# Layer change of a two-layer network: lo parts of the weights on GpSimd, token sums in a place of their own, the sixth weight unit one round later

**Trace summary.** How to read it: one execution, slowest core, us unless ns; L and a number is a source line. 1 busy time by engine, 2 the same in 40 slices (tenths; PEclk the granted TensorE clock), 3 DMA queues, 4 the chain that set the end, 5 groups by cost and what they waited for, 6 DMA issues and landing times.

```text
span 835.2 us, 17138 instructions
## 1 busy us (share of the span) xinstructions
PE 806.5 (97%) x6781; PEld 738.5 (88%) x6781; DVE 543.9 (65%) x1296; ACT 315.6 (38%) x619; POOL 194.2 (23%) x199
## 2 busy tenths in 40 slices
PE   8999999999999999999999999958999999999997
PEld 7899999999999988788878888748989999998997
DVE  8787555555667546554663377757787687677667
ACT  4655333333344342334333334353342342353330
POOL 1000111111112102100110131173463463464110
PEclk9999999999999999999999999978999999999999
DMA  7451111111111201410110311220002001200001
GB/s 291 147 203 49 55 49 49 56 48 50 55 49 52 79 25 49 152 58 2 48 49 14 130 38 38 77 84 29 2 10 76 29 2 38 77 1 25 33 1 59
DMA packets 15394, 49.66 MB, mean 59 GB/s; under 512 B 2224, under 2 KB 5808, under 8 KB 14544
## 3 DMA queue, kind: packets, MB, share of 16 engines
q1 hardware_dynamic: 15248, 48.49, 16.5%
q10 hardware_dynamic: 64, 0.05, 0.0%
HBM read 39.09 MB, written 8.26 MB: 57 GB/s over the span
## 4 chain that ended last, share of the span: by engine, by line
PE 82%; DVE 9%; issue 4%; ACT 3%; POOL 1%; DMA 0%; ACTq 0%; DVEq 0%
PE ps_gv L1542 21%; PE ps_out L1566 16%; PE ps_gv L1548 10%; PE ps_out L1684 4%; PE ps_pair L1684 4%; DVE w_sum L1215 4%; PE ps_out L1656 3%; PE ps_out L1657 3%; PE ps_out L1658 3%; PE ps_gv L1656 2%; PE ps_gv L1658 2%; PE ps_gv L1657 2%; PE ps_pair L1516 1%; ACT w_hi L680 1%; PE ps_pair L1498 1%
## 5 line engine op out<-in xcount | busy, mean ns | idle before, releaser
L1542 PE MATMUL ps_gv<-x_hi,w_hi 128*128 128x384 f32 (+1 forms) x504 | 182.7, 362 | 1.2 <-ACT x_hi L680 1.1
L1542 PE MATMUL ps_gv<-x_hi,w_lo 128*128 128x384 f32 (+1 forms) x504 | 180.5, 358 | 0.0
L1548 PE MATMUL ps_gv<-x_lo,w_hi 128*128 128x384 f32 (+1 forms) x504 | 153.4, 358 | 0.0
L1120 DVE TENSOR_TENSOR h_sb<-act_sb,ps_gv 128x384 f32<-128x384 f32 (+1 forms) x84 | 51.2, 609 | 112.9 <-PE ps_gv L1548 112.9
L680 ACT ACTIVATE h_hi<-h_sb 128x384 fp32r<-128x384 f32 (+1 forms) x84 | 48.0, 571 | 161.2 <-DVE h_sb L1120 160.8
L1542 PEld LDWEIGHTS ps_gv<-x_hi,w_hi 128*128 128x128 f32 x504 | 94.6, 188 | 10.6 <-ACT w_hi L680 1.3
L1542 PEld LDWEIGHTS ps_gv<-x_hi,w_lo 128*128 128x128 f32 x504 | 94.7, 188 | 8.0
L1548 PEld LDWEIGHTS ps_gv<-x_lo,w_hi 128*128 128x128 f32 x504 | 93.3, 188 | 8.8
L729 ACT ACTIVATE act_sb<-ps_gv 128x384 f32<-128x384 f32 (+1 forms) x84 | 45.0, 536 | 130.4 <-PE ps_gv L1548 130.4
L578 POOL TENSOR_TENSOR inbuf<-inbuf,decay 112x512 f32<-112x512 f32 x18 | 23.2, 1290 | 286.9 <-DVE decay L1006 268.4
L1084 DVE TENSOR_TENSOR h_lo<-h_sb,h_hi 128x384 fp32r<-128x384 f32 (+1 forms) x84 | 52.0, 619 | 49.8 <-ACT h_hi L680 49.8
(11 more groups left out here) (265 smaller groups left out, 1740.6 us busy)
## 6 DMA issues: line engine op xcount, KB each, us to landing
inbuf<-att_in SPq DMA_DIRECT2D x23, 704.0 KB, 4.6
mid<-w SPq DMA_DIRECT2D x12, 576.0 KB, 7.5
inbuf<-att_in SPq DMA_DIRECT2D x23, 256.0 KB, 2.9
inbuf<-w SPq DMA_DIRECT2D x6, 768.0 KB, 4.3
out<-acc SPq DMA_DIRECT2D x24, 192.0 KB, 1.9
kept<-mid SPq DMA_DIRECT2D x3, 1152.0 KB, 4.1
raw<-kept SPq DMA_DIRECT2D x3, 1152.0 KB, 5.2
mid<-att_in SPq DMA_DIRECT2D x1, 704.0 KB, 8.9
```

What stands on the lines that cost most here:

```text
L1120: nc.vector.tensor_tensor(h_sb[:, 0:w], act_sb[:, 0:w], ps_val[:, 0:w], ALU.mult).then_inc(h_done, 1)
L1542: mm(bank, w_at(half, f, c + k * P, total=total), x_hi[:, k, 0:w], start=(k == 0 and half == 0), stop=False)
L1548: return mm(bank, w_at(0, f, c + k * P, total=total), x_lo[:, k, 0:w], start=False, stop=(k == KT - 1))
```

**Timings so far.**

| what | before |
|---|---|
| median of 3 runs | 837.99 us (837.75 to 838.35) |
| profiled execution | 836.98 us, span 835.2 us |
| PE busy | 806.5 us (97%) |
| DVE, ACT, POOL busy | 543.9, 315.6, 194.2 us |
| PE idle in 541 to 547, 547 to 553, 559 to 565, 571 to 577 us | 2.41, 4.57, 3.84, 2.47 us |
| PE waits for ACT's t_r after 600 us | 4.2 us in 3 waits |

**Task.**

```python
# attention with a decaying state, then two dense layers on its tokens
for t in range(S):                      # B, H, S, D = 4, 8, 768, 48
    state = alpha[:, :, t, :, None] * state + einsum('bhd,bhe->bhde', k[:, :, t], v[:, :, t])
    y[:, :, t] = einsum('bhd,bhde->bhe', q[:, :, t], state)
x = y.transpose(0, 2, 1, 3).reshape(3072, 384)
x = (sigmoid(x @ w_gate) * (x @ w_val)) @ w_out1          # layer 1, d_ff 1536
out = maximum(maximum(x @ w1, x @ w2), x @ w3) @ w_out2   # layer 2, d_ff 768
```

**Modification.** POOL makes the lo parts of weight units 0 to 4 (`w2_low`), which VectorE made before; VectorE's sums of unit j move from step 3 + 2j of the last tile to step 2 + 2j, and still wait for the lo part of unit j - 1. The first pair's token sums are formed ahead in memory of their own, so that eleven of its fifteen are split during layer 1 and four (14, 9, 3, 7) after it. Unit 5 is made in round 1 in place of round 0. The late token sums of the later pairs go from VectorE to POOL (`sums_beside`), and ScalarE copies product 5 ahead of the last h parts of the round before. The scratch for dynamic DMA is made smaller to free memory.

```diff
@@ -58,9 +58,10 @@
 W_OUT, W_SUMS = 4 * P, 4 * P + DM
 USE = (5, 2, 13, 10, 4, 0, 6, 14, 9, 3, 7, 1, 11, 12, 8)
 AHEAD = {r: i for i, r in enumerate((12, 6, 4, 2, 0, 5, 1))}
+NEXT = {r: i for i, r in enumerate((10, 7, 11, 8))}
 PLAIN = {13: (1, 1), 14: (0, 1), 9: (1, 2), 3: (0, 0)}
-LATE = {10: ((1, 0), (1, 1)), 7: ((1, 2), (0, 2)), 11: ((0, 2), (0, 0)), 8: ((1, 2), (1, 0))}
-EARLY = 7
+FIRST_USE = USE[:7] + USE[11:] + USE[7:11]
+EARLY = 11
 
 
...
@@ -90,6 +91,11 @@
         flag_i = sb("flag_i", [1, 1], I32)
 
 
+        plain = ExitStack()
+        sums_x = plain.enter_context(nc.sbuf_tensor("sums_x", [P, 8, HALF], F32))
+        plain.close()
+        xc_h = sb("xc_h", [P, 8, HALF], F32R)
+        x_seven = sb("x_seven", [P, HALF])
         first = ExitStack()
 
         def sb1(name, shape, dt=F32):
...
@@ -362,7 +365,11 @@
         def xc_sum(r):
 
             i = USE.index(r)
-            return sums[:, 7 + 2 * i if i < 6 else 51 if i == 6 else 25 + 2 * (i - 7) if i < 11 else 33 + 2 * (i - 11), :]
+            if r == 7:
+                return x_seven[:, :]
+            if i >= 11:
+                return sums_x[:, 2 * (i - 11) + 1, :]
+            return sums[:, 7 + 2 * i if i < 6 else 51, :]
 
         def raw_at(t, k):
...
@@ -600,40 +608,62 @@
 
             def xc_rest(p, r):
 
-                n = 15 * p + USE.index(r)
-                pool.wait_ge(xc_hi_done, n + 1)
+                pool.wait_ge(xc_hi_done, nth(p, r))
                 tt(xc(1, r), xc_source(p, r), xc(0, r).bitcast(F32), ALU.subtract).then_inc(xc_lo_done, 1)
 
             def first_sums():
 
                 pool.wait_ge(x_lo_done, TILES * KT)
                 pool.wait_ge(kept_out, 32)
-                x12 = t_s[:, 1, :]
-                tt(x12, first_at(1, 0), first_at(0, 0), ALU.subtract).then_inc(xs_step, 1)
+                tt(xc_sum(12), first_at(1, 0), first_at(0, 0), ALU.subtract).then_inc(xs_step, 1)
                 tt(xc_sum(2), first_at(0, 2), first_at(0, 1), ALU.subtract).then_inc(xs_step, 1)
-                tt(xc_sum(10), first_at(1, 0), first_at(1, 1), ALU.subtract).then_inc(xs_step, 1)
+                tt(xc_sum(10), first_at(1, 0), first_at(1, 1), ALU.subtract)
                 pool.wait_ge(xs_step, 2)
-                tt(xc_sum(6), first_at(1, 1), x12, ALU.subtract).then_inc(xs_step, 1)
+                tt(xc_sum(6), first_at(1, 1), xc_sum(12), ALU.subtract).then_inc(xs_step, 1)
                 tt(xc_sum(0), first_at(1, 2), xc_sum(2), ALU.subtract).then_inc(xs_step, 1)
-                pool.wait_ge(xs_step, 5)
-                tt(xc_sum(4), first_at(0, 1), xc_sum(6), ALU.subtract).then_inc(xs_step, 1)
+                pool.wait_ge(xs_step, 4)
+                tt(xc_sum(4), first_at(0, 1), xc_sum(6), ALU.subtract)
                 tt(xc_sum(5), first_at(1, 1), xc_sum(0), ALU.subtract).then_inc(xs_done, 1)
+                tt(xc_sum(1), first_at(0, 0), first_at(1, 2), ALU.subtract)
+                tt(xc_sum(11), first_at(0, 2), first_at(0, 0), ALU.subtract)
+                tt(xc_sum(8), first_at(1, 2), first_at(1, 0), ALU.subtract)
+                tt(xc_sum(7), first_at(1, 2), first_at(0, 2), ALU.subtract).then_inc(xl_done, 1)
 
             def sums_ahead(p):
 
...
+            def sums_beside(p):
+
+                if p == 1:
+                    pool.wait_ge(w2_lo_done, NF2)
+                tt(ahead(10), raw_at(1, 0), raw_at(1, 1), ALU.subtract).then_inc(xl_done, 1)
+                tt(ahead(7), raw_at(1, 2), raw_at(0, 2), ALU.subtract).then_inc(xl_done, 1)
+                tt(ahead(11), raw_at(0, 2), raw_at(0, 0), ALU.subtract).then_inc(xl_done, 1)
+                tt(ahead(8), raw_at(1, 2), raw_at(1, 0), ALU.subtract).then_inc(xl_done, 1)
+
+            def w2_low(j):
+
+                pool.wait_ge(w2_hi_done, j + 1)
+                lo, raw_lo = j * W2F, (j % 2) * INC + RAW2["1a"]
+                tt(w_lo[:, lo:lo + W_SUMS], inbuf[:, raw_lo:raw_lo + W_SUMS],
+                   w_hi[:, lo:lo + W_SUMS].bitcast(F32), ALU.subtract)
+                tt(w_lo[:, lo + W_SUMS:lo + W2F], w_sum[:, :],
+                   w_hi[:, lo + W_SUMS:lo + W2F].bitcast(F32), ALU.subtract).then_inc(w2_lo_done, 1)
 
             def h_rest(n, t, u):
                 pool.wait_ge(hh_done[t], 2 * n + u + 1)
@@ -641,21 +671,13 @@
                    ALU.subtract).then_inc(hl_done[t], 1)
 
             first_sums()
-            for r in USE[:EARLY]:
+            for j in range(NF2 - 2):
+                w2_low(j)
+                for r in FIRST_USE[:EARLY][3 * j:3 * j + 3]:
+                    xc_rest(0, r)
+            for r in FIRST_USE[EARLY:]:
                 xc_rest(0, r)
-            for r in USE[EARLY:10]:
-                xc_rest(0, r)
-            pool.wait_ge(val_done, TILES * NF1)
-            tt(xc_sum(7), first_at(1, 2), first_at(0, 2), ALU.subtract).then_inc(xl_done, 1)
-            xc_rest(0, 7)
-            pool.wait_ge(out_done, TILES)
-            pool.wait_ge(h_lo_done, TILES * NF1)
-            tt(xc_sum(1), first_at(0, 0), first_at(1, 2), ALU.subtract).then_inc(xl_done, 1)
-            tt(xc_sum(11), first_at(0, 2), first_at(0, 0), ALU.subtract).then_inc(xl_done, 1)
-            tt(xc_sum(12), first_at(1, 0), first_at(0, 0), ALU.subtract).then_inc(xl_done, 1)
-            tt(xc_sum(8), first_at(1, 2), first_at(1, 0), ALU.subtract).then_inc(xl_done, 1)
-            for r in USE[11:]:
-                xc_rest(0, r)
+            w2_low(NF2 - 2)
             for n in range(DUOS * ROUNDS):
                 p, d = n // ROUNDS, n % ROUNDS
                 if n > 0:
@@ -667,6 +689,7 @@
                 if d == 1 and p + 1 < DUOS:
                     sums_ahead(p + 1)
                 if d == 2 and p + 1 < DUOS:
+                    sums_beside(p + 1)
                     for r in USE[:11]:
                         xc_rest(p + 1, r)
                 if n < DUOS * ROUNDS - 1:
...
 
-                i = USE.index(r)
                 if p > 0:
                     act.wait_ge(product_done[r], 2 * ROUNDS * p)
-                    if r in LATE:
-                        act.wait_ge(xl_done, 5 + 4 * (p - 1) + list(LATE).index(r) + 1)
-                    elif i == 0:
+                    if r in NEXT:
+                        act.wait_ge(xl_done, 4 * (p - 1) + NEXT[r] + 2)
+                    elif r == 5:
                         act.wait_ge(xs_done, p + 1)
-                elif i == 0:
+                elif r == 5:
                     act.wait_ge(xs_done, 1)
-                elif i == EARLY:
+                elif r == 1:
+                    act.wait_ge(xl_done, 1)
+                elif r == FIRST_USE[EARLY]:
                     act.wait_ge(val_done, TILES * NF1)
-                elif r == 7:
-                    act.wait_ge(xl_done, 1)
-                elif i == 11:
-                    act.wait_ge(xl_done, 5)
                 copy(xc(0, r), xc_source(p, r)).then_inc(xc_hi_done, 1)
 
             def after_step(f):
@@ -870,7 +890,7 @@
                     if f % 2 == 1:
                         w2_high((f - 3) // 2)
                     else:
-                        for r in USE[:EARLY][f - 4:f - 2]:
+                        for r in FIRST_USE[:EARLY][3 * (f - 4) // 2:3 * (f - 2) // 2]:
                             xc_high(0, r)
                 return go
 
-                    act.wait_ge(w2_lo_done, NF2)
-                else:
+                if n > 1:
                     act.wait_ge(stored, 16 * GROUPS * (n // ROUNDS))
                 copy(acc[:, g, :], o_bank[G % 2][:, 0:DM]).then_inc(o_copied, 1)
 
-            for r in USE[EARLY:11]:
+            for r in FIRST_USE[EARLY:]:
                 xc_high(0, r)
             for n in range(DUOS * ROUNDS):
                 p, d = n // ROUNDS, n % ROUNDS
                 late, copies = d == 2 and p + 1 < DUOS, d == 1
+                copy_p5(n, 0)
+                copy_p5(n, 1)
                 if n > 0:
                     h_high(n - 1, 1, 0)
                     h_high(n - 1, 1, 1)
                 if d == 0 and p > 0:
                     xc_high(p, 8)
-                copy_p5(n, 0)
-                copy_p5(n, 1)
                 if late:
                     xc_high(p + 1, 5)
                 copy_z2(n, 0)
@@ -947,9 +963,6 @@
                     o_copy(n, 0)
                 copy_p13(n, 0)
                 copy_p13(n, 1)
-                if n == 0:
-                    for r in USE[11:]:
-                        xc_high(0, r)
                 if late:
                     xc_high(p + 1, 13)
                     xc_high(p + 1, 10)
@@ -957,8 +970,6 @@
                 copy_p4(n, 1)
                 if copies:
                     o_copy(n, 1)
-                if n == 0:
-                    w2_high(NF2 - 1)
                 if late:
                     xc_high(p + 1, 4)
                     xc_high(p + 1, 0)
@@ -974,6 +985,8 @@
                     xc_high(p + 1, 11)
                 if copies:
                     o_copy(n, 3)
+                if n == 1:
```

(189 more changed lines are left out.)

**Forecast.** TensorE was taken to bound the kernel except at the change of layers. From 838 us, 12 us given back and 18 us added in the last tile made 844 us, range 835 to 853.

**After the run.** The edit cost 0.66% of the run time.

The kernel after takes 844.49 us (843.74 to 846.08, four runs) against 838.17 us for the kernel before beside it: ratio 1.0066, 95% interval 1.0047 to 1.0085. It is slower by 0.7%. The profiled execution has a span of 844.3 us, where before had 835.2 us. These spans lie 9.1 us apart and the medians only 6.3, since the profiled execution of before (836.98 us) is one of its short ones and that of the kernel after (846.08 us) the longest of its four.

A forecast was written before the change was run, and what follows sets the result against it.

The forecast's parts named there:

- The sign: The whole kernel was forecast slower by over 0.2%, with chance 0.77.
- the change of layers: Where TensorE idles 2.4, 4.6 and 3.8 us and runs at a low clock; most of this waiting was to go.
- the first unit: Weight unit 0's sums in the last tile; the forecast charged only units 1 to 4 and gave it no cost.
- unit 5: Weight unit moved from round 0 to round 1, which was to take it in largely in slack.
- the gap at the change of layers: TensorE's waits between the layers and from 571 to 577 us; about 8 of 13.3 us were to come back.
- the changes of pairs: Where pairs change, product 5 copied first and late sums leaving VectorE were to give back 3 us.
- the four units: Units 1 to 4 in the last tile: VectorE's sums wait for POOL's lo part ahead of its multiply; cost 18 us.
- 1 of clock: TensorE's low granted clock at the layer change; 1 us was to come back.
- The rival: Last tile: VectorE has slack for POOL's lo part, four waits cost 2 us each, 834 us; faster by over 0.2%: chance 0.18.

**Why the prediction was right.**

**The time and the sign.** Slower by 6 us was forecast, 844 us with 835 to 853; it is 844.49 us. The sign and the chain that decides it were right: four units in which VectorE waits for GpSimd cost more than the change of layers gives back. That the total came within 0.5 us is in part luck. The net of the traces is +9.1 us (835.2 to 844.3), not the +6 that was added up and not the +6.3 of the medians, and the terms missed on both sides: the first unit, put at nothing, cost 6.2 us; unit 5, put at next to nothing, cost 4.2 ahead of round 2; the gap at the change of layers gave 13.5 us and not 9, the changes of pairs 4.5 and not 3, and the four units cost 16.2 and not 18.

**The main cause.** GpSimd's lo parts stand in a serial chain ahead of VectorE's multiply. VectorE forms the sums of the next weight unit in the same memory that the lo part of the last one reads, so it has to wait, and its multiply comes behind the sums. With nothing changed but the lo parts of units 0 to 3 put back on VectorE, the kernel took 829.3 us in place of 844.5: the 15.2 us between them are this cause, more than the whole loss against before. VectorE did nothing in those waits (four of 6.9 us), so this is the length of the chain and not two engines in each other's way. Less load on VectorE (543.9 to 525.0 us busy) was no gain, since its load was not the limit: before, TensorE was (busy 13.0 of 13.0 us from 503 to 516 us), and after, the longest path through one step.

**The cost of units 1 to 4.** Forecast: 2.8 us for ScalarE's hi part, 5.3 to 5.8 for the lo part, 3.6 to 4.8 for seventeen sums, 0.7 for the multiply, together 12.4 to 14.1; measured 12.4. The multiply behind that was forecast 3.5 us later; measured 4.7, since TensorE's product comes out of a wait at a low clock. Two steps forecast at 16 to 17.6 us; measured 17.1, the low end of the first part and 1.2 us too little in the second. The whole term forecast at 18 us; measured 16.2 from step 3 to step 11 (68.3 against 52.1 us), as two steps of before took 13.0 on the mean and not 12.1: that was twice one step of 6.0 us, and the step with the sums in it took 7.2.

**The step that was missing.** I gave unit 0 no cost; it was 6.2 us. Its sums moved to a step in which GpSimd forms eleven token sums, and from the eighth on each of VectorE's sums took one of GpSimd's, about 1.05 us in place of 0.28. With four of GpSimd's sums put behind the first lo part, the step's multiply came 3.2 us and the next one 4.8 us earlier; the later unit's sums were slowed by 3.1 us in return, and the kernel took 844.2 us: this is contention of the two engines and not a wait for the weights to be loaded. The Trainium skill, in "SBUF — State Buffer", section "Who interferes with whom", states that a VectorE instruction with two SBUF inputs contends with a GpSimd instruction that reads SBUF, and that the port pair they share is an exclusive lock. This case agrees: with the sums put one step later, the lo part of h (`h_lo`, two SBUF operands) took 3.78 us beside a GpSimd operation of 3.24, in place of 0.69, and the multiply with a PSUM operand stayed at 0.69.

**What the change of layers gives back.** Forecast: 8 us in the gap, 1 of clock and 3 where pairs change, 12 in all; measured 13.4 from the last multiply to the end. In the gap it was more (last multiply to the first output group of round 1: 37.8 us before, 24.3 after, so 13.5). Of that, unit 5's leaving round 0 is 3.6 us, by the run with it put back. The rest is most likely the token sums made ahead; no run undid these alone. At the three changes of pairs 4.5 us came back (the output groups start 13.06 us later than before ahead of the first change and 8.54 behind the last), and TensorE's three waits there, 4.2 us, for ScalarE's copy of product 5 are gone. The last 0.6 us of the difference lie behind the last output group.

**The term in the wrong column.** "Round 1 gains unit 5, largely in slack" failed: its lo part ends at 609.58 us, after TensorE wants it. TensorE waits 2.4 us ahead of round 2, and then some ten matmuls take 0.32 us each in place of 0.17; behind them the output groups start 4.2 us later against before than ahead of them. It all but cancels the 4.5 us at the pairs. With unit 5 put back in round 0 the kernel took 845.8 us, so moving it was worth nothing that the times can tell.

**The rival.** That VectorE had slack for GpSimd's lo part, and the time would be 834 us, is excluded: the four waits were 6.9 us each and not 2. There is slack only if the sums stand a step later. With that alone changed the kernel took 834.8 us, faster than before, and even then VectorE waited up to 3.2 us for a lo part and its own operations were held up by it.

**What to carry to other kernels.**

Before work goes to a free engine, follow the one step in which its result is wanted: a slower engine inside a serial chain costs its whole difference each time, however idle it is otherwise (here 5.3 against 2.7 us in four chains, and 15.2 us in all, as TensorE's products behind its waits were slower too). Look also at what runs beside it: here VectorE's operations with two operands in SBUF took turns with GpSimd's, so many short ones were hurt most, and moving four of GpSimd's sums by two steps for the most part only moved the collision (844.2 us for 844.5). A change made of parts is worth splitting: the part that paid (-13.4 us) and the part that cost (+22.4 us) were nearly independent, and with just the lo parts undone the kernel was 1.2% faster than before.

**What the runs showed of the hardware that I had not expected.**

- A 128-column sum of VectorE takes 0.28 us alone and about 1.05 us beside a row of GpSimd's 384-column operations; in turn those took 1.06 us in place of 1.01. The short operations carry the cost.
- TensorE's waits here cost more than their length. After a wait of 2.8 us a value product took 3.9 us (508.14 to 512.05 us in the chain), 0.43 us for each matmul of 512 columns, where the nine matmuls of such a product take 2.2 us, 0.23 each, with no wait ahead (503.14 to 505.34 us); the granted clock was 0.88 from 499 to 511 us. That is why 2.7 us taken out of the chain were worth 4.0 to 4.3 us in each unit. The Trainium skill, in "TensorE: Matmul & The Clock Gate", section "Part 1: The HAM clock gate", puts the idle clock at 1.2 GHz. Both groups behind a wait agree: 0.43 us for 512 columns, and 0.32 us for 384 behind the wait ahead of round 2, are 1.2 columns a nanosecond.
- GpSimd's two lo operations took 2.12 us for 896 columns and 3.23 for 1408. The Trainium skill, in "GPSIMD Engine Reference", section "Engine selection", has it about 2 times slower than VectorE for two inputs. This case agrees: 5.35 us against VectorE's 2.65 for the same unit, 2.0 times.
